# Score products of one attention chunk over 104 rows of TensorE instead of 40, with the transposed keys kept block diagonal per pair of heads

### What does this kernel compute?

```
m_new = max(f + m, i);  f_stab = exp(f + m - m_new);  i_stab = exp(i - m_new)
C = f_stab * C + i_stab * outer(v, k);   n = f_stab * n + i_stab * k
y = sigmoid(o) * (C q) / max(|n q|, 1)
```

### What does the change do?

`kT` becomes [128, 4 pairs, 2, 128]. Slot 0 of a pair holds the keys of the even head in rows 0 to 39 and zeros in the rows of the odd one; slot 1 the other way round. A matmul with slot 0 or 1 as weights and the whole `qT` of the pair (104 rows) gives the scores of one head, since the rows of the other are multiplied by zeros. S0 now covers heads 0 to 3 and S1 heads 4 to 7, with as many matmuls and columns as before. `decay_rhs`, `pT` and the D products follow in this division. ACT fills `kT` with two copies in place of one. POOL writes the zeros once at the start, in two more memsets, the second behind a wait of its own. To make room, `mhi` (8 rows in use) and `Frow` share one buffer, at rows 32 and 0.

```diff
--- before.py
+++ after.py
@@ -152,7 +152,7 @@
         o_in = sb("o_in", [P, G, H, D])
         tho = sb("tho", [P, H, D])
         qT = sb("qT", [P, PAIRS, CH])
-        kT = sb("kT", [P, PAIRS, CH])
+        kT = sb("kT", [P, PAIRS, 2, CH])
         decay_rhs = sb("decay_rhs", [P, H, CH], F32R)
         dx = sb("dx", [P, 2, H // 2, CH])
         pT = sb("pT", [P, H, CH])
@@ -175,13 +175,13 @@
         fi = sb("fi", [H, 2, TW])
         mrow = sb("mrow", [H, TW])
         mlast = sb("mlast", [H, 1])
-        Frow = sb("Frow", [H, TW])
+        Frow_mhi = sb("Frow_mhi", [64, TW])
+        Frow = Frow_mhi[0:H, :]
         cap = sb("cap", [H, NT])
         vals = sb("vals", [H, 2 * G])
         vals_rhs = sb("vals_rhs", [H, 2 * G, H])
         gt = sb("gt", [64, TW])
         mstack = sb("mstack", [P, TW])
-        mhi = sb("mhi", [P, TW])
         decay_lhs = sb("decay_lhs", [P, TW], F32R)
         gt_tok = sb("gt_tok", [P, 2 * G * H + G * 40])
         gexp_in = sb("gexp_in", [P, 3, G, H])
@@ -294,7 +294,7 @@
         s_load_win = [sem(f"s_load_win{p}") for p in range(2)]
         s_load_w2 = [sem(f"s_load_w2{p}") for p in range(2)]
         s_group = [sem(f"s_group{g}") for g in range(G)]
-        N_CONST, N_CONST_DVE, GATE_STEPS = 14, 15, 3 * G + 6
+        N_CONST, N_CONST_DVE, GATE_STEPS = 16, 15, 3 * G + 6
 
 
 
@@ -465,7 +465,9 @@
                 elif what == "kT":
                     act.wait_ge(s_kT_mm, BACK + n + 1)
                     act.wait_ge(s_S_mm, BACK + 2 * n)
-                    a.copy(kT[0:KP, :, :], quad(A[2])[0:KP]).then_inc(s_kT, 1)
+                    for one, rows in ((0, slice(0, HP)), (1, slice(HP, KP))):
+                        last = a.copy(kT[rows, :, one, :], quad(A[2])[rows])
+                    last.then_inc(s_kT, 1)
                     if g == 0:
                         act.wait_ge(s_gexp_in, t + 1)
                         act.wait_ge(s_kw, BACK + G * t)
@@ -623,13 +625,13 @@
                     dve.wait_ge(s_gate_step, step + 3 * G + 2)
                     vec.tensor_tensor(vals_rhs[:, :, :], wide(vals[:, :], H, 2 * G, H), mid(sel[0:H, :], H, 2 * G, H), ALU.mult).then_inc(s_vals_rhs, 1)
                     dve.wait_ge(s_gate_step, step + 3 * G + 3)
-                    vec.tensor_copy(mhi[32:32 + H, :].bitcast(F32R), gt[32:32 + H, :]).then_inc(s_gate_step, 1)
+                    vec.tensor_copy(Frow_mhi[32:32 + H, :].bitcast(F32R), gt[32:32 + H, :]).then_inc(s_gate_step, 1)
                     dve.wait_ge(s_D_mm, BACK + 2 * G * t)
                     vec.tensor_copy(decay_lhs[0:H, :], gt[0:H, :]).then_inc(s_gate_step, 1)
                 else:
                     dve.wait_ge(s_gate_step, step + 3 * G + 4)
-                    vec.tensor_scalar(mstack[64:64 + H, :], mhi[32:32 + H, :], -1.0, None, ALU.mult)
-                    vec.tensor_tensor(mstack[96:96 + H, :], mhi[32:32 + H, :], gt[32:32 + H, :], ALU.subtract).then_inc(s_gates_set, 1)
+                    vec.tensor_scalar(mstack[64:64 + H, :], Frow_mhi[32:32 + H, :], -1.0, None, ALU.mult)
+                    vec.tensor_tensor(mstack[96:96 + H, :], Frow_mhi[32:32 + H, :], gt[32:32 + H, :], ALU.subtract).then_inc(s_gates_set, 1)
                     dve.wait_ge(s_gate_step, step + 3 * G + 5)
                     vec.tensor_tensor(decay_lhs[32:32 + H, :], gt[0:H, :], decay_lhs[0:H, :].bitcast(F32), ALU.subtract).then_inc(s_b_split, 1)
 
@@ -656,7 +658,7 @@
                     dve.wait_ge(s_S_mm, BACK + 2 * n + half + 1)
                     dve.wait_ge(s_dx, 2 * n + half + 1)
                     dve.wait_ge(s_intra_mm, BACK + n)
-                    vec.tensor_tensor(pT[:, half::2, :], quad(A[1 - half]), dx[:, half], ALU.mult).then_inc(s_pT, 1)
+                    vec.tensor_tensor(pT[:, 4 * half:4 * half + 4, :], quad(A[1 - half]), dx[:, half], ALU.mult).then_inc(s_pT, 1)
                 elif what == "inter":
                     dve.wait_ge(s_inter_mm, BACK + n + 1)
                     dve.wait_ge(s_gx, BACK + t + 1)
@@ -779,16 +781,19 @@
             for held in (s_kw, s_hid_lo, s_w2_lo):
                 pool.sem_inc(held, BACK)
             for ap, value in ((ident[:, :], 0.0), (maskF[:, :], 0.0), (sel[:, :], 0.0), (minus_half[:, :], -0.5),
-                              (q_in[:, :, :, D:HP], 0.0), (k_in[:, :, :, D:HP], 0.0), (kw[:, :, D:HP], 0.0), (v_in[:, :, :, D:DA], 1.0)):
+                              (q_in[:, :, :, D:HP], 0.0), (k_in[:, :, :, D:HP], 0.0), (kw[:, :, D:HP], 0.0), (v_in[:, :, :, D:DA], 1.0),
+                              (kT[0:HP, :, 1, :], 0.0)):
                 gp.memset(ap, value).then_inc(s_const, 1)
-            pool.wait_ge(s_const, 8)
+            pool.wait_ge(s_const, 9)
+            gp.memset(kT[HP:P, :, 0, :], 0.0).then_inc(s_const, 1)
+            pool.wait_ge(s_const, 10)
             gp.affine_select(out=ident[:, :], in_=ident[:, :], compare_op=ALU.not_equal, fill=1.0, base=0,
                              pattern=[[-1, P]], channel_multiplier=1).then_inc(s_const, 1)
 
             gp.affine_select(out=maskF[:, :], in_=maskF[:, :], compare_op=ALU.is_ge, fill=-BIG, base=0,
                              pattern=[[1, P]], channel_multiplier=-1).then_inc(s_const, 1)
             for r in range(4):
-                pool.wait_ge(s_const, 10 + r)
+                pool.wait_ge(s_const, 12 + r)
                 gp.affine_select(out=sel[:, :], in_=sel[:, :], compare_op=ALU.not_equal, fill=1.0, base=-32 * r,
                                  pattern=[[-1, H]], channel_multiplier=1).then_inc(s_const, 1)
             pool.wait_ge(s_const, N_CONST)
@@ -797,8 +802,9 @@
             def decay(n, g, half):
 
                 pool.wait_ge(s_D_mm, BACK + 2 * n - 1 + half)
-                gp.tensor_tensor(decay_rhs[:, half::2, :], mid(mstack[:, g * CH:(g + 1) * CH], P, H // 2, CH),
-                                 wide(sel[:, half::2], P, H // 2, CH), ALU.mult).then_inc(s_decay_rhs, 1)
+                heads_of = slice(half * H // 2, (half + 1) * H // 2)
+                gp.tensor_tensor(decay_rhs[:, heads_of, :], mid(mstack[:, g * CH:(g + 1) * CH], P, H // 2, CH),
+                                 wide(sel[:, heads_of], P, H // 2, CH), ALU.mult).then_inc(s_decay_rhs, 1)
 
             def att(what, g, t):
                 n = G * t + g
@@ -896,7 +902,7 @@
                         pe.wait_ge(s_upd, n)
                     else:
                         pe.wait_ge(s_x_lo, BACK + n)
-                    te.matmul(quad(A[2 * half]), decay_lhs[0:KQ, g * CH:(g + 1) * CH], decay_rhs[0:KQ, half::2, :], start=True, stop=False)
+                    te.matmul(quad(A[2 * half]), decay_lhs[0:KQ, g * CH:(g + 1) * CH], decay_rhs[0:KQ, 4 * half:4 * half + 4, :], start=True, stop=False)
                     te.matmul(quad(A[2 * half]), identR[:, :], mid(maskR[:, :], P, H // 2, CH), start=False, stop=True).then_inc(s_D_mm, 1)
                 elif what in ("S0", "S1"):
                     half = int(what[1])
@@ -904,9 +910,9 @@
                     pe.wait_ge(s_kT, n + 1)
                     if half:
                         pe.wait_ge(s_dx, 2 * n + 1)
-                    for c in range(4):
-                        r = HP * half
-                        last = te.matmul(A[1 - half][:, c * CH:(c + 1) * CH], kT[r:r + D, c, :], qT[r:r + D, c, :], start=True, stop=True)
+                    for n_head in range(H // 2):
+                        c, one = (half * H // 2 + n_head) // 2, n_head % 2
+                        last = te.matmul(A[1 - half][:, n_head * CH:(n_head + 1) * CH], kT[0:KP, c, one, :], qT[0:KP, c, :], start=True, stop=True)
                     last.then_inc(s_S_mm, 1)
                 elif what == "inter":
                     pe.wait_ge(s_pT, BACK + 2 * n + 1)
```

### Where does the old version spend its time?

The page is one execution under the profiler, slowest core; times in us unless marked ns, Lnnn a source line. Parts: engine busy times, 40 slices in busy tenths (PEclk is TensorE's granted clock), DMA queues, the critical chain, the costliest instruction groups (busy, mean ns, idle before and its releaser), DMA issues.

```text
span 539.5 us, 9907 instructions
## 1 busy us (share of the span) xinstructions
PE 509.5 (94%) x3113; PEld 485.2 (90%) x3113; DVE 365.5 (68%) x710; ACT 203.3 (38%) x508; POOL 233.1 (43%) x250
## 2 busy tenths in 40 slices
PE   5889888999999999999999999999999999998996
PEld 4778788998999999998999899999899899997996
DVE  7634589557899847346899848444999842228885
ACT  1322244434453532324453432324453432235452
POOL 3520066552564723423464723424374632223764
PEclk9755599999999999999899999999999999999999
DMA  7633742122333394000343477000333420003553
GB/s 129 162 63 49 148 134 78 50 70 47 73 111 107 83 143 68 1 1 24 66 124 88 105 119 95 0 0 0 76 108 106 103 73 2 0 1 77 129 140 97
DMA packets 80725, 41.14 MB, mean 76 GB/s; under 512 B 51548, under 2 KB 80684, under 8 KB 80684
## 3 DMA queue, kind: packets, MB, share of 16 engines
q1 hardware_dynamic: 80684, 40.65, 33.7%
HBM read 38.67 MB, written 1.97 MB: 75 GB/s over the span
## 4 chain that ended last, share of the span: by engine, by line
PE 41%; issue 25%; DVE 12%; POOL 12%; DMA 5%; ACT 2%; SPq 2%; POOLq 0%; DVEq 0%; ACTq 0%
PE bank L955 21%; PE bank L963 7%; POOL w L825 5%; POOL hidT L833 4%; PE bank L966 3%; PE bank L909 2%; PE bank L921 2%; DMA shared<-in_moe_w_in 2%; POOL decay_rhs L800 2%; DVE win L708 2%; DMA shared<-in_moe_w_out 1%; DVE u L738 1%; DMA shared<-in_moe_w_gate 1%; PE bank L915 1%; SPq L340 1%
## 5 line engine op out<-in xcount | busy, mean ns | idle before, releaser
L833 POOL TENSOR_TENSOR hidT<-hid,hidT 128x384 fp32r<-128x384 f32 x112 | 117.8, 1052 | 240.3 <-ACT hidT L494 238.9
L494 ACT CAST hidT<-hid 128x384 fp32r<-128x384 f32 x112 | 57.5, 513 | 142.7 <-DVE hid L721 86.1
L955 PE MATMUL bank<-x2T,win 128*128 128x384 f32 x512 | 103.2, 346 | 1.2 <-ACT x2T L535 0.7
L955 PEld LDWEIGHTS bank<-x2T,win 128*128 128x128 f32 x512 | 90.4, 194 | 2.1 <-issue 0.9
L955 PE MATMUL bank<-xT,wg 128*128 128x384 f32 x384 | 77.5, 344 | 5.0 <-DVE u L715 4.2
L715 DVE SCALAR_TENSOR_TENSOR u<-th,bank 128x384 f32<-128x384 f32 x48 | 26.6, 553 | 78.6 <-ACT th L516 75.8
L955 PE MATMUL bank<-xT,wv 128*128 128x384 f32 x384 | 76.1, 341 | 0.0
L963 PE MATMUL bank<-w,hidT 128*128 128x320 f32 x384 | 69.5, 316 | 4.7 <-POOL w L825 4.6
L955 PEld LDWEIGHTS bank<-xT,wg 128*128 128x128 f32 x384 | 66.5, 191 | 7.0 <-issue 4.8
L955 PEld LDWEIGHTS bank<-xT,wv 128*128 128x128 f32 x384 | 68.2, 191 | 0.5
L963 PEld LDWEIGHTS bank<-w,hidT 128*128 128x128 f32 x384 | 58.5, 188 | 9.4 <-POOL w L825 6.9
(11 more groups left out here) (127 smaller groups left out, 706.2 us busy)
## 6 DMA issues: line engine op xcount, KB each, us to landing
shared<-in_moe_w_out SPq DMA_DIRECT2D x38, 320.0 KB, 5.3
shared<-in_moe_w_in SPq DMA_DIRECT2D x34, 256.0 KB
shared<-in_moe_w_in SPq DMA_DIRECT2D x34, 128.0 KB
q_in<-in_q SPq DMA_DIRECT2D x12, 160.0 KB, 4.5
k_in<-in_k SPq DMA_DIRECT2D x12, 160.0 KB, 4.8
v_in<-in_v SPq DMA_DIRECT2D x12, 160.0 KB, 4.6
o_in<-in_o_gate SPq DMA_DIRECT2D x12, 160.0 KB, 4.3
shared<-in_moe_w_gate SPq DMA_DIRECT2D x6, 256.0 KB
```

Source lines behind the costliest of these rows:

```text
L494: a.copy(hidT[:, i % NH, 0], hid[:, i % 2]).then_inc(s_hid_hi, 1)
L833: gp.tensor_tensor(hidT[:, i % NH, 1], hid[:, i % 2], hidT[:, i % NH, 0].bitcast(F32), ALU.subtract).then_inc(s_hid_lo, 1)
L955: last = te.matmul(dst, w[:, blk, col:col + P], x[:, part, xb, :], start=(n == 0), stop=(n == len(terms) - 1))
```

### What were the times without the change?

| | |
|---|---|
| three timed runs | 541.23, 541.06 and 547.64 us, median 541.23 us |
| profiled execution, span from first to last instruction | 539.5 us |
| median of the runs less that span | 1.7 us |
| PE busy | 509.5 us, 94% |
| PEld busy | 485.2 us, 90% |
| DVE busy | 365.5 us, 68% |
| POOL busy | 233.1 us, 43% |
| ACT busy | 203.3 us, 38% |
| mean granted TensorE clock | 0.953 |
| score products (L909) | 192 matmul instructions, 31.3 us busy |

### What did the forecast say?

PE, busy 94% of the span, was taken as the bound. Woven blocks -4.1, key copies +0.9 and prologue blocks -0.8 sum to -4.0 us, from a median of 541.2 to 537.2; range 533.3 to 541.5.

### What happened to the run time?

Faster: a run takes 1.1% less time than it did.

The changed kernel takes **535.76 us** (median of 20 runs, 530.48 to 541.57), the kernel before 541.14 (median of 20, 536.56 to 547.64). The ratio is 0.9887 with a 95% interval of [0.9859, 0.9915]: 6.1 us less, 4.6 to 7.6, under the 2% taken as the bound of "faster". Some executions of each kernel fall in a slower state and are left out of the ratio, which is why it is not that of the two medians. The forecast was 537.2 and a gain of 4.0.

A forecast was written before the change was run, and what follows sets the result against it.

The forecast's parts named there:

- The price of a block, 0.39 us: Each score block on PE falls from 1.29 to 0.90 us at full clock, a gain of 0.39.
- the idle time goes with the few rows: PE's idle weight loads before the 24 score blocks, 11.5 us in all, were put down to their few rows, not data.
- Three of the six blocks pay: In woven tiles three of six score blocks per tile gain time, the others wait for DVE: 9 x 0.39 = 3.5 us.
- The 0.38 lost at the copy: S1 of chunk 1's gain lengthens PE's wait for DVE's copy of the first layer's result, by 0.4.
- the 0.8 before `w`: Gains of S0 and S1 of chunk 2 lengthen PE's wait before `w` at the chunk's end, by 0.8.
- The 0.56 more: In the first woven tile, 0.56 us of chunk 2's two blocks passes through a gap where DVE waits for PE.
- The key copies: A second ACT copy adds 0.47 us (bounds 0.3 to 0.58): hidden in woven tiles, 0.9 at two prologue chunks.
- The memsets' 1.2 us are covered by ACT's 2.31 us: At the start, two memsets delay `ident` by 1.2 us, covered by ACT's 2.31 us wait for a weight piece: nothing.
- The clock in the prologue: Rival: the prologue's clock rises earlier, time from 535 to 527 us; chance 0.09, of which 0.05 below 530.4.
- as long and as many columns before, and nothing rose: Reason given against an earlier clock rise in the prologue: the score blocks had not raised the clock before.
- The load is not hidden: Rival: inside score blocks each 104-row weight load waits for the matmul before it, 1.4 us per block, 543.1; chance 0.08.
- The added work on the path: Rival: memsets' 1.2 us and the key copy's 0.47 at all twelve chunks delay PE, 543.1 us; chance 0.06.

The follow-up runs named there:

- DVE lighter: 64 DVE subtractions for the low half of `win`'s last rows left out: of the kernel before, ratio 0.9704; of the change, 0.9527; both against the kernel before.
- added work: Kernel before plus a second key copy into an unread buffer and two memsets, score products still on 40 rows; ratio 1.0030 against the kernel before.
- late zeros: The change with the two memsets of `kT` behind all other constants, only the score products waiting for them; ratio 0.9831 against the kernel before.
- prologue alone: Kernel before with 104 rows only in tile 0's 6 score blocks, separation of the heads left out there; ratio 0.9895 against the kernel before.
- woven part alone: Kernel before with 104 rows only in the 18 woven score blocks, separation of the heads left out there; ratio 0.9959 against the kernel before.
- split moved: The change with DVE's second split of `win` moved behind its copy of the first layer's result; ratio 0.9811 against the kernel before.
- The split moved with the late zeros: The change with DVE's second `win` split behind the copy and the `kT` memsets behind other constants; ratios 0.9730 and 0.9707 against the kernel before.

### Why was the prediction right, and where it was not?

The time fell in the range, 1.4 us below the forecast. The sign was right; the gain was 6.1 us (4.6 to 7.6) against 4.0. That it came so near is luck in part, since two things that the sum did not hold, a clock that rose earlier and a stall, have opposite signs.

- **The price of a block, 0.39 us: right.** 0.38 on the timeline, at the edges as said. That "the idle time goes with the few rows" was too narrow: 64 rows have the same gap.
- **Three of the six blocks pay: right on the whole**, shown from both sides: 3.4 us for the eighteen blocks is as much as nine of them, and with DVE lighter all six of a tile pay. The 0.38 lost at the copy stands where it was forecast; the 0.8 before `w` was lost in small waits ahead of it (0.16, 0.22), not in that one. The 0.56 more that I gave the first woven tile did not come (1.0 in all), while the third got four blocks.
- **The key copies: priced too low, without effect.** 64 and 40 partitions cost what 104 do, but the pitch grew from 0.47 us for one copy to 1.19 for the two, so the second adds 0.72, outside the bounds of 0.3 to 0.58. In the prologue that is 1.4 instead of 0.9. All of the added work together, with 0.48 for the second copy, measured +1.6 [-0.5, +3.8].
- **"The memsets' 1.2 us are covered by ACT's 2.31 us": held in one profile of the change and failed in the other.** `ident` and all behind it came 1.0 us later. Where chunk 0 ran at half clock ACT was no longer waiting for the weights, and late zeros bring 0.85 at the keys' copy and 1.3 at the first gate, one profile against one. The cover was one row of one execution, and it depended on the clock.
- **The clock in the prologue: the step that was wrong.** It was a rival with a chance of 0.09, and it happened: first gate 5.2 us earlier in the profile, and -5.7 us [-8.2, -3.2] for the prologue's six blocks alone, where 0.8 was in the sum. My reason against it, "as long and as many columns before, and nothing rose", held for the old blocks (the clock was 0.50 throughout this piece in all five profiles without the new ones) and said nothing of the new, which differ in rows and in the gaps between them. I also read the clock row too coarsely: the second slice stood at 7, so a part of chunk 0 was at half clock already, and in the changed kernel that slice fell to 5.
- **The load is not hidden**: excluded by the pitch of 0.13 at 95.27. **The added work on the path**: about 1 us at the start in one profile, nothing at the woven chunks that could be seen.
- Unforeseen: the stall of 3.65 us, at the head of the loop's second round.

### What carries over to other kernels?

An idle gap in front of every block of matmuls on half of the array's rows is a price of changing over to them and back: take it from the timeline (start to start, less the known neighbours), and ask at each block who comes last behind it, since only where PE itself does is the price paid back. When such an edit shortens a stretch at half clock, count on the clock to answer too, and never take cover from a wait in a stretch whose clock may change. If half of the blocks don't pay, look at what the other engine does just ahead of the wait: here one DVE step moved behind a copy shortened each first layer by 1.5 us, about as much as the score blocks gained in it.

### What did the runs show of the hardware?

- Entering and leaving a block of matmuls on 40 or on 64 rows, between blocks on 104 or 128, cost 0.25 us before the first load and the rest of 0.38, some 0.13, behind the last, alike, at full clock.
- Between D0 of chunk 2 and the first gate the granted clock was at 2.4 GHz for part or all of the time in the nine profiles with 104 rows in the prologue's score blocks, and at 1.2 throughout in the five without. What in the blocks does it is open.
- Instructions are fetched while the kernel runs, and PE stood still beside such a fetch: 3.6 to 4.0 us in the six profiles with 28 packets of them (the change twice, added work, prologue alone, woven part alone, split moved), never in the eight with 19. In the eight the second round of the loop over the woven passes brings no packet before its last 1.3 us; in the six it brings nine by then, and the first two come just ahead of the stall. The split moved with the late zeros had 19 twice, the unedited change 28 twice. That it hangs on how the program lies in memory is a guess; timed runs don't show packets, so whether every run of those kernels has the stall is open too.
- A DVE instruction can stand behind one of POOL. In all 14 traces a split of `win` that starts while none of POOL's tensor operations runs takes 0.41 to 0.43 us (128 x 256 elements) or 0.29 (64 x 128). One that starts while such an operation runs ends 0.28 to 0.36 us (128 x 256) or some 0.15 (64 x 128) behind the end of that operation, however long this still had to go: up to 1.26 us in all. An operation of POOL that starts after the split doesn't lengthen it. The 1.15 above stood behind `decay_rhs`, the 0.41 behind nothing. In the kernel before this happens to 63 of the 128 splits and costs some 35 of DVE's 365 us, which is a good part of why DVE has no slack in the woven tiles. What makes it so no run shows.
- Two copies of ACT follow each other at 0.47 us when both start at row 0, and at 0.59 when they are on rows 0 to 63 and 64 to 103; then the operation behind them also starts only 0.60 later. Why is open.
- Open: the last layer of tile 3, which the change does not touch, took 46.4 to 49.1 us across the profiles of kernels with the full split, with no pattern I could name. A variant with 40-row blocks for which neighbours alternate between the halves of the array wasn't tried.
